# One exact attention and MLP kernel: transposed blocks in three whole banks, and the hash with fewer matmuls

## The diff under test

The twelve transposed blocks of two query tiles fill three PSUM banks of four blocks (the first four of the even tile; its last two with the first two of the odd one; the last four of the odd one) and are evicted in three pieces of 512 columns on each engine, where there were four of 384; the two banks are used in turn. The bit sums take two matmuls a half: one weight tile holds the upper part of the projection and, 64 rows on, the lower one. The lower sums land in rows of their own; ScalarE evicts them negated, and VectorE compares the upper sums with them. The codes' constant comes from a row of ones in `bits`, and the marks need no constant per code on VectorE. The second code matmul moves to the next head's first tile, the mark moves behind the lower parts, and the comparison moves from tile 3 to tile 4. In the second MLP the matmuls `h2` of tile 2 run ahead of the loop, and the first normalisation runs ahead of the next row maximum.

```diff
-BIG = float(2 ** 100)
-KROW = 32
+A, EPS = float(2 ** 120), float(2.0 ** -40)
+BITROWS = 32
...
-            p_hi = sb(att, "p_hi", [P, 2, P + DH], F32R)
-            p_lo = sb(att, "p_lo", [P, 2, P + DH], F32R)
+            p_both = sb(att, "p_both", [P, 2, P], F32R)
+            p_up = sb(att, "p_up", [P, 2, P], F32R)
+            minus_lo = sb(att, "minus_lo", [BITROWS, HALF], F32)
...
+            def bank_of(jj, g):
+                return (3 * (jj // 2) + g) % 2
+            def fills(t, jj, g):
+                return 9 * t + (3 * (jj // 2) + g) // 2
+            def blocks(tile, jj, g):
+                gg = (jj // 2) % 2
+                if g == 0:
+                    return tile[:, gg, 0:4, 0, :]
+                if g == 2:
+                    return tile[:, gg, 2:6, 1, :]
+                first = tile[:, gg, 0, 1, :]
+                return bass.AP(first.tensor, first.offset, [first.ap[0], [7 * P, 2], [2 * P, 2], [1, P]])
+            def bankful(jj, g):
+                b = ptr[bank_of(jj, g)]
+                return b[:].rearrange("p (a c) n -> p a c n", a=2) if g == 1 else b[:]
...
+                nc.gpsimd.memset(p_both[:].bitcast(F32), 0.0).then_inc(c_zero, 1)
+                nc.gpsimd.memset(p_up[:].bitcast(F32), 0.0).then_inc(c_zero, 1)
                 nc.gpsimd.memset(rowsum[:], 1e-9).then_inc(c_zero, 1)
+                nc.gpsimd.memset(bits[:].bitcast(F32), 0.0).then_inc(c_zero, 1)
+                pool.wait_ge(c_zero, 5)
+                nc.gpsimd.memset(bits[BITROWS:BITROWS + 1].bitcast(F32), 1.0).then_inc(c_one, 1)
...
-                def exp(n, i, j):
+                def exp(t, jj):
+                    if jj == 2 * QT:
+                        t, jj = t + 1, 0
+                    n, i = 2 * QT * t + jj, 2 * t + jj // QT
                     if not exists(n, NQ):
                         return
                     act.wait_ge(s_max, n + 1)
-                    upto(s_tr[1], act, n - 1)
-                    if j % QT == 0:
+                    if jj % 2 == 0:
+                        upto(s_te, act, QT * t + jj // 2)
+                    else:
+                        upto(s_tr[bank_of(jj - 2, 2)], act, fills(t, jj - 2, 2) + 1)
+                    if jj % QT == 0:
                         upto(s_den, act, i - 1)
...
+                def lower_sums(i):
+                    if not exists(i, NHEAD):
+                        return
+                    act.wait_ge(s_bits, i + 1)
+                    upto(s_bit, act, i)
+                    nc.scalar.activation(minus_lo[:], pm[DH:DH + BITROWS, 0:HALF], ACT.Copy,
+                                         scale=-1.0).then_inc(s_neg, 1)
+                def probs_hi(t, jj, g):
+                    b = bank_of(jj, g)
+                    act.wait_ge(s_tr[b], fills(t, jj, g) + 1)
...
+                    nc.scalar.activation(blocks(pt_hi, jj, g), bankful(jj, g), ACT.Copy).then_inc(s_ph[b], 1)
...
+                lower_sums(0)
...
-                            exp(n + 1, i + (j == QT - 1), (jj + 1) % (2 * QT))
-                            act.wait_ge(s_tr[0], n + 1)
+                            exp(t, jj + 1)
+                            if j == 4:
+                                lower_sums(i + 2)
                             if j % 2 == 0:
                                 upto(s_pv, act, 2 * GROUPS * t + GROUPS * h + j // 2 - 1)
-                            gg, c = (jj // 2) % 2, jj % 2
-                            nc.scalar.activation(pt_hi[:, gg, 0:3, c, :], ptr[0][:, 0:3, :],
-                                                 ACT.Copy).then_inc(s_ph[0], 1)
-                            act.wait_ge(s_tr[1], n + 1)
-                            nc.scalar.activation(pt_hi[:, gg, 3:6, c, :], ptr[1][:, 0:3, :],
-                                                 ACT.Copy).then_inc(s_ph[1], 1)
+                                probs_hi(t, jj, 0)
+                                if j == 0 and isinstance(i, int) and i == 0:
+                                    lower_sums(i + 1)
+                            else:
+                                probs_hi(t, jj, 1)
+                                probs_hi(t, jj, 2)
...
-                    dve.wait_ge(s_bits, i + 1)
-                    nc.vector.tensor_scalar(bits[:], pm[:, 0:HALF], 0.0, None,
+                    dve.wait_ge(s_neg, i + 1)
+                    if isinstance(i, int) and i == 0:
+                        dve.wait_ge(c_one, 1)
+                    nc.vector.tensor_tensor(bits[0:BITROWS], pm[0:BITROWS, 0:HALF], minus_lo[:],
                                             ALU.is_gt).then_inc(s_bit, 1)
...
-                                            bias_sb[:, 0:1], bias_sb[:, 1:2], ALU.add,
-                                            ALU.max).then_inc(s_mk, 1)
+                                            -EPS, None, ALU.max).then_inc(s_mk, 1)
...
+                def probs_lo(t, jj, g):
+                    b = bank_of(jj, g)
+                    dve.wait_ge(s_ph[b], fills(t, jj, g) + 1)
+                    nc.vector.tensor_tensor(blocks(pt_lo, jj, g), bankful(jj, g), blocks(pt_hi, jj, g),
+                                            ALU.subtract).then_inc(s_pl[b], 1)
...
                             row_max(n + 2, jj)
-                            first = isinstance(i, int) and i == 0
-                            if j == 1 and first:
-                                mark(i + 1, 0)
-                            if j == 0 and not first or j == 2 and first:
-                                mark(i + 1, 1)
-                            if j == 5:
-                                mark(i + 2, 0)
-                            gg, c = (jj // 2) % 2, jj % 2
-                            for b in range(2):
-                                dve.wait_ge(s_ph[b], n + 1)
-                                nc.vector.tensor_tensor(pt_lo[:, gg, 3 * b:3 * b + 3, c, :],
-                                                        ptr[b][:, 0:3, :],
-                                                        pt_hi[:, gg, 3 * b:3 * b + 3, c, :],
-                                                        ALU.subtract).then_inc(s_pl[b], 1)
-                                if j == 5 and b == 0:
+                            if j == 4:
+                                bit(i + 2)
+                            if j % 2 == 0:
+                                probs_lo(t, jj, 0)
+                            else:
+                                probs_lo(t, jj, 1)
+                                if j == 5:
                                     row_sums(i, h)
+                                probs_lo(t, jj, 2)
                             if j == 0 and first:
                                 bit(i + 1)
-                            if j == 3:
-                                bit(i + 2)
+                            if j == 0 and not first:
+                                mark(i + 1, 1)
+                            if j in (1, 2) and first:
+                                mark(i + 1, j - 1)
                             if j == 5:
                                 invert_sums(i, h)
...
-                    wh, wl = (z[:].rearrange("p a n -> p (a n)")[:, P * half:P * half + P] for z in (p_hi, p_lo))
-                    nc.tensor.matmul(o, wh, qk_hi[:, cols], start=(half == 0), stop=False)
-                    nc.tensor.matmul(o, wl, qk_hi[:, cols], start=False, stop=False)
-                    last = nc.tensor.matmul(o, wh, qk_lo[:, cols], start=False, stop=(half == 1))
+                    nc.tensor.matmul(o, p_both[:, half, :], qk_hi[:, cols], start=(half == 0), stop=False)
+                    last = nc.tensor.matmul(o, p_up[:, half, :], qk_lo[:, cols], start=False, stop=(half == 1))
                     if half == 1:
                         last.then_inc(s_bits, 1)
...
-                def transposes(n, j, b):
-                    pe.wait_ge(s_exp, n + 1)
-                    upto(s_pl[b], pe, n)
-                    for k in range(3):
-                        kt = 3 * b + k
-                        last = nc.tensor.transpose(ptr[b][:, k, :], probs[:, j % 2, P * kt:P * kt + P],
-                                                   id_sb[:])
-                    last.then_inc(s_tr[b], 1)
-                def pv(g, i, s, gg, half):
+                def transposes(t, jj):
+                    pe.wait_ge(s_exp, 2 * QT * t + jj + 1)
+                    odd = jj % 2
+                    plan = [(0, 1, 0), (1, 1, 1), (2, 2, 0), (3, 2, 1), (4, 2, 2), (5, 2, 3)] if odd else [
+                        (0, 0, 0), (1, 0, 1), (2, 0, 2), (3, 0, 3), (4, 1, 2), (5, 1, 3)]
+                    for kt, g, at in plan:
+                        b = bank_of(jj, g)
+                        if (kt, g) in ((0, 0), (4, 1), (2, 2)):
+                            upto(s_pl[b], pe, fills(t, jj, g))
+                        last = nc.tensor.transpose(ptr[b][:, at, :], probs[:, odd, P * kt:P * kt + P], id_sb[:])
+                        if (kt, g) in ((3, 0), (1, 1), (5, 2)):
```

(143 more changed lines are left out.)

## What the kernel has to compute

```python
q_bits = (np.einsum('bhsd,dk->bhsk', q, proj) > 0)      # k_bits likewise
q_bucket = np.sum(q_bits * powers, axis=-1)              # powers = 1, 2, .. 32
mask = q_bucket[:, :, :, None] == k_bucket[:, :, None, :]
scores = np.where(mask, scale * q @ k.T, -1e9)
attn = softmax(scores)                                   # sum + 1e-9
x = attn @ v                                             # to 1536 x 512
h = x @ w_in                                             # 512 x 2048
x = (h * np.tanh(softplus(h))) @ w_out
h = x @ w_in2                                            # 512 x 1024
s = h * softmax(h)
out = (layernorm(s) * g_ln) @ w_out2
```

## The kernel as it stood

| what | us |
|---|---|
| time, median of 3 runs | 667.55 (666.12 to 667.59) |
| the profiled execution, its span | 666.4, 664.2 |
| busy over the span: TensorE, VectorE, ScalarE, GpSimd | 645.1, 464.5, 364.5, 159.5 |
| busy in the 40 us from 145 to 185 (attention): TensorE, VectorE, ScalarE, GpSimd | 38.75, 35.25, 31.06, 26.33 |
| DMA share of the same 40 us | 0.77 |
| one turn of the loop, two heads (exponential on the chain at 125.66 and at 155.80) | 30.14 |
| granted clock | 1.00 in every stretch |

### Profiler output for the unedited kernel

One profiled execution on the slowest core, in us unless ns is written; L12 is line 12 of the kernel. 1 busy time (PEld: TensorE's weight loads), 2 busy tenths in 40 slices (PEclk: granted clock), 3 DMA queues, 4 the chain that ended last, 5 costly groups with the idle time before them and its releaser, 6 DMA issues.

```text
span 664.2 us, 10644 instructions
## 1 busy us (share of the span) xinstructions
PE 645.1 (97%) x3516; PEld 554.8 (84%) x3516; DVE 464.5 (70%) x903; ACT 364.5 (55%) x731; POOL 159.5 (24%) x136
## 2 busy tenths in 40 slices
PE   8889999999999999999999999999999899999998
PEld 5788898999989898888888888888888788888886
DVE  4878888988898995986556555576666655554553
ACT  5677777777777795765445444465555222222222
POOL 4256677656676651000000000000000000000000
PEclk9999999999999999999999999999999999999999
DMA  7768677686877521222000000011110000000001
GB/s 211 197 159 215 152 209 181 159 207 178 212 175 201 152 67 30 95 96 65 0 1 0 1 2 0 17 47 48 48 49 17 0 17 16 32 18 16 33 16 48
DMA packets 26468, 56.21 MB, mean 85 GB/s; under 512 B 6464, under 2 KB 9024, under 8 KB 26432
## 3 DMA queue, kind: packets, MB, share of 16 engines
q1 hardware_dynamic: 26000, 55.58, 31.3%
q10 hardware_dynamic: 432, 0.17, 0.1%
HBM read 25.41 MB, written 3.19 MB: 43 GB/s over the span
## 4 chain that ended last, share of the span: by engine, by line
PE 86%; issue 4%; DVE 3%; ACT 2%; POOL 2%; DMA 1%; SPq 1%; DVEq 0%; POOLq 0%
PE h L355 10%; PE out L1191 10%; PE probs_t L803 7%; PE acc L1048 7%; PE acc L1049 7%; PE acc L1050 7%; PE pv_out L820 6%; PE h L337 6%; PE h L338 6%; PE h L336 6%; PE scores L794 4%; PE scores L795 4%; PE y_t L1178 2%; ACT probs L594 1%; DVE marks L677 1%
## 5 line engine op out<-in xcount | busy, mean ns | idle before, releaser
L687 DVE TENSOR_SCALAR_CACHE_REDUCE junk<-scores 128x768 bf16<-128x768 f32 x96 | 91.7, 956 | 20.7 <-PE scores L795 17.4
L725 DVE TENSOR_TENSOR pt_lo<-probs_t,pt_hi 128x384 fp32r<-128x384 f32 x192 | 98.8, 550 | 4.3 <-ACT pt_hi L642 4.0
L1078 POOL TENSOR_TENSOR st<-st 128x1 f32<-128x1 f32 x12 | 6.6, 551 | 394.5 <-DVE st L1137 394.5
L925 ACT ACTIVATE u_sb<-h 128x512 f32<-128x512 f32 x48 | 28.7, 598 | 112.5 <-PE h L338 112.5
L594 ACT ACTIVATE probs<-scores,nmax 128x768 f32<-128x768 f32 x96 | 86.9, 906 | 2.4 <-DVE junk L687 2.4
L803 PE MATMUL probs_t<-id_sb,probs 128*128 128x128 f32 x576 | 81.3, 274 | 4.1 <-DVE pt_lo L725 2.4
L820 PE MATMUL pv_out<-pt_hi,v_hl 128*128 128x256 f32 x288 | 79.2, 304 | 0.0
L803 PEld LDWEIGHTS probs_t<-id_sb,probs 128*128 128x128 f32 x576 | 67.0, 140 | 14.5 <-ACT probs L594 8.6
L820 PE MATMUL pv_out<-pt_lo,v_hl 128*128 128x256 f32 x288 | 72.6, 282 | 0.0
L642 ACT ACTIVATE pt_hi<-probs_t 128x384 fp32r<-128x384 f32 x96 | 47.2, 492 | 39.0 <-PE probs_t L803 38.9
L794 PE MATMUL scores<-k_hl,q_hh 128*128 128x384 f32 x192 | 65.8, 342 | 2.0 <-ACT probs L594 0.6
(11 more groups left out here) (127 smaller groups left out, 1554.4 us busy)
## 6 DMA issues: line engine op xcount, KB each, us to landing
w_raw<-in_w SPq DMA_DIRECT2D x16, 512.0 KB, 3.9
qk_raw<-in_qk_t SPq DMA_DIRECT2D x15, 384.0 KB, 4.6
q_hh<-qk_hi SPq DMA_DIRECT2D x30, 192.0 KB, 3.8
w_raw<-in_w SPq DMA_DIRECT2D x16, 256.0 KB, 2.6
v_raw<-in_v SPq DMA_DIRECT2D x16, 192.0 KB, 2.8
q_lm<-qk_lo SPq DMA_DIRECT2D x16, 192.0 KB, 4.3
k_hl<-qk_lo SPq DMA_DIRECT2D x16, 192.0 KB, 4.4
moved<-pv_sb SPq DMA_DIRECT2D x16, 192.0 KB, 3.0
```

The costliest lines, as they stand in the source:

```text
L687: nc.vector.tensor_scalar(junk[:, j % 2], ps[j % 2][:, :, 0:HALF], -SCALE, None, ALU.mult, ALU.min, accum_out=nmax[:, j % 2:j % 2 + 1]).th ...
L725: nc.vector.tensor_tensor(pt_lo[:, gg, 3 * b:3 * b + 3, c, :], ptr[b][:, 0:3, :], pt_hi[:, gg, 3 * b:3 * b + 3, c, :], ALU.subtract).then_ ...
```

## A guess before measuring

TensorE was taken to bound attention, busy 38.75 of 40 us, with VectorE close behind at 35.25. Savings 5.5 + 4 + 3 + 1.5 less 0.5 and 1 gave 12.5 us: 655 us predicted, between 649 and 662; faster 0.86.

## Measured

Faster: a run takes 1.0% less time than it did.

The kernel after takes 660.38 us (median of 4 runs, 659.29 to 661.21) beside 667.42 us of the kernel before (median of 4), a ratio of 0.9898 with a 95% interval of 0.9877 to 0.9919: 7.0 us, or 1.0%, faster. The forecast was 655 us and a gain of 12.5 us. The profiled execution, at 661.21 us the longest of the four, has a span of 659.4 us, 4.8 us under the span of the one before.

What follows compares the result with a forecast made beforehand.

Steps and rivals of the forecast that it cites:

- Two matmuls a head fewer: Bit sums in attention: consecutive matmuls start 0.17 us apart, so 16 heads give 16 x 0.35 = 5.5 us saved.
- The second code matmul no longer waits for the mark: Attention: this matmul waited 4.1 us in all for VectorE's mark; coming a tile later removes nearly all, 4 us saved.
- The transposes' wait for the exponential: Attention: transposes' weight loads waited 6.7 us because VectorE's maxima come late; a shorter VectorE saves 3 us of it.
- Second MLP: Matmuls that ran later fill the 2.2 us wait ahead of the first transposes; half may return at tile two; 1.5 us saved.
- New waits for the bank order: Attention: two long subtractions behind an odd tile's maximum may delay the even tile's last transposes; net 1 us or so lost.
- The extra ScalarE step at the start: Start-up chain: an added ScalarE step costs about 0.5 us.
- GpSimd and the transfers as the way to a slower kernel: Attention: if this chain and fuller odd tiles stall TensorE over 0.9 us a head, time ends near 670 us; slower 0.08.

## Review

### Why the prediction was right in direction and too large in size

The kernel became 7.0 us faster (ratio 0.9898, 0.9877 to 0.9919), within the range of 649 to 662 us but near its upper end, where 12.5 us had been forecast. The main cause of the shortfall: once TensorE and VectorE were faster, a round of GpSimd work and transfers that TensorE's order had just hidden became the bound. In heads 5 to 15 of the kernel after, the matmul that reads GpSimd's split of q and k started 0.24 or 0.25 us behind the end of that split in ten cases of eleven; in the kernel before the distance was up to 2.5 us, 1.2 in the mean. With that round taken off TensorE in both kernels (GpSimd's finishing of x ahead of its wait, the first weights behind the first copies, and copies of q and k of 128 columns instead of 768), the kernel after took 644.05 us and the kernel before 663.27. So the change saves 19.2 us where this round does not bind, and 12.2 us of that are lost to it. The forecast of 12.5 us thus had two errors of opposite sign: the savings were worth more than was summed, and the round, put at nothing in the sum, took 12.2 us back. That the time fell within the range is in part luck.

- *Two matmuls a head fewer, 5.5 us.* Borne out only roughly. Left out alone from the kernel before, they shortened heads 2 to 14 by 0.38 us each, against 0.35 us from the distance of the starts, but the last eight of these by 0.23 us each. That run as a whole gained 3.3 us, since head 2 came 1.4 us later.
- *The second code matmul no longer waits for the mark, 4 us.* Right in that no such wait is left in the trace.
- *The transposes' wait for the exponential, 3 of 6.7 us.* Too small. With the round out of the way, this wait of the weight loads is gone entirely, as are the waits of the weight loads ahead of the hash (5.4 us for marks and 3.5 us of issue, from 25 to 225 us). Heads 2 to 14 took 13.76 us each, where the kernel before with the same cuts took 15.05. Of these 1.29 us the two matmuls are 0.23 to 0.38. The other 0.9 us or more a head, some 15 us over 16 heads where 4 + 3 us were summed for this and the wait for the mark, can only be waiting, and the likely causes are a shorter VectorE (nine subtractions of 685 ns for twelve of 551, marks of 532 ns for 674) and a later place for the marks. Neither was tried alone.
- *Second MLP, 1.5 us.* Right: from its first matmul to the end 1.85 us less. The matmuls of tile 2 fill the 2.2 us ahead of the first transposes, and 0.3 us returned.
- *New waits for the bank order, 1 us against.* Wrong: TensorE's wait for the lower parts went from 2.4 to 0.7 us, in both cases over the whole span. The sum was off too: 48 waits of 0.1 us less the 1.8 us of before are 3.0 us and not 1.
- *The extra ScalarE step at the start, 0.5 us against.* Not seen: the first exponential came 0.27 us earlier in the trace. The start did lose time, but elsewhere: TensorE reached the wait for GpSimd's split of head 3's q and k earlier, the split began only when the copies of head 2 had landed, at 37 us in both kernels, and after the longer idle time the clock stood at 0.50 to about 46 us. Head 2 began 1.9 us later than before in this pair of traces. With the first MLP weights issued behind those copies, head 3 began 4.4 us earlier and the kernel took 657.11 us.
- *GpSimd and the transfers as the way to a slower kernel.* This is the step that failed. The prediction saw that the chain of moved halves, sum and split was nearly as long as a head, but kept it as a rare case with a time of 670 us and took nothing from the sum for it. It should have been a floor under the time of a head. The kernel before had only 1.2 us in the mean between the end of the split and its reader, and in some heads 0.2. Such a slack is spent once and not once a head: after that TensorE goes at the pace of the round, unless the round gets shorter as well. From head 6 to head 14 two heads went from 30.1 us to 29.6 and no further, where TensorE alone would have reached 27.5.

The alternative, that the fuller banks and VectorE's longer pieces hold TensorE, is refuted by the run with all three cuts, in which TensorE was busy in 120 of 120 us. Less sure is which leg of the round counts most: the cut copies shorten a leg of it and also lighten the DMA engines for every other transfer (their share fell from 0.78 to 0.49, 145 to 185 us), and the two were not told apart. GpSimd's reordering alone gave the kernel after 659.17 us, not to be told from 660.38, although its one traced execution showed two heads in 28.6 us; alone in the kernel before it gave nothing (ratio 0.9993). The first weights moved alone gave 657.11 us, nearly all of the gain at the start: heads 2 to 14 took 178.01 us instead of 178.28. The cut copies were not tried without the reordering.

### What to carry to other kernels

A saving on the bounding engine has a ceiling: before summing what it saves, follow the loop once through the slower engines and the transfers, from a buffer's release to its next use, and read how long before its reader each result is ready, in every turn and not in one (here 0.2 to 2.5 us, 1.2 in the mean). That slack is what the bounding engine can gain once. What it can gain in every turn is limited by the length of the round itself, so the sum is cut to that unless the change also shortens the round: here 1.3 us a head were saved on TensorE and VectorE, and about 0.3 us a head came through. Two kernels with the suspected round cut in both tell the worth of a change from what its surroundings let through: here 19.2 us and 7.0 us.

### What the runs showed of the hardware

In the traced pair the granted clock fell after a TensorE gap that was longer than before. In the kernel before, a gap of 1.6 us in the stretch from 37 to 41 us, with 2.42 of 4 us busy, left it at 1.00. In the kernel after TensorE was busy for 1.08 of those 4 us, and the clock was at 0.50, which is 1.2 GHz, to about 46 us: 18 matmuls in 4 us instead of 31. In this pair an earlier arrival at the same wait cost more than it gained. The kernel before is not free of it: of 19 further executions of it the five with a mean granted clock of 1.000 took 664.3 to 666.2 us, and the five with 0.994 or 0.995 took 668.4 to 669.2. The Trainium skill, page "TensorE: Matmul & The Clock Gate", section "What's actually happening", names the same two levels, 1.2 and 2.4 GHz; the trace agrees, with matmuls of 384 columns starting 0.32 us apart at the lower one and 0.17 us at the higher.

The time from issue to landing of one and the same copy, `k_hl<-qk_lo`, was 8.98 us at the start of the kernel after, behind two loads of 0.5 MB, 5.2 us at the same place with the loads issued behind it, and about 5 us in the loop (4.93 and 5.13 us), where the DMA share was about 0.8.
